# Gated products and layer one's sums held in their PSUM banks, and threshold and guard as one-input operations

## The chip, the cores and the metric

The kernel runs on one core of a Trainium2 chip, in float32 with TensorE's products taken from rounded parts. The metric is the device time of one execution in microseconds. Five engines work side by side and meet through semaphores: TensorE (PE in the rows, its weight loads PEld) multiplies matrices into PSUM, VectorE (DVE), ScalarE (ACT) and GpSimd (POOL) work elementwise, SyncE (SP) issues most transfers. TensorE's results land in PSUM banks, here of 512 float32 columns for each of 128 partitions. The lines named L... are those of the kernel before.

## The reference

Attention with a threshold, and then two layers of a feed-forward network over its output:

```python
# q, k, v: (4 batches, 8 heads, 576, 64); w_in (512, 2048), w_out (2048, 512), for each layer
scores = scale * q @ k.T
thresh = max(scores, axis=-1) - tau
attn = exp(where(scores >= thresh, scores, -1e9) - max)     # softmax over what is kept
attn = attn / (sum(attn) + 1e-09)
x = attn @ v                       # regrouped to 2304 tokens x 512
h = x @ w_in;  g = h * clip(h + 3, 0, 6) / 6;  x = g @ w_out        # layer one
h = x @ w_in2; g = max(h, 0) ** 2;             y = g @ w_out2       # layer two
```

## The kernel before, in words

**Products in three parts.** Every float32 factor is split into a rounded high part and the rest, a low part (`w_hi`, `w_lo`; `x_hi`, `x_lo`; `g_hi`, `g_lo`; `p_hi`, `p_lo`; k, q and v too). A product is then hi x hi + lo x hi + hi x lo, three matmuls into the same bank (`three`, L774 to L776). ScalarE writes each high part as a copy, and VectorE or GpSimd subtracts it from the source for the low part. GpSimd makes the low parts of the weights (L399), of k, q and v; VectorE those of x, g and the probabilities.

**Blocks and slots.** The 2304 tokens are five blocks of 384, 512, 512, 512 and 384. Block n passes through the two layers while the attention of block n+1 is made in the gaps. For each block there are four stages (layer one with the first and second half of the 2048 hidden columns, and layer two the same) of 16 slots each. A slot is one unit of 512 x 128 weights, twelve matmuls. In a stage, slots 0 to 7 (k below FC) make one group of 128 hidden columns each, in a bank of its own; slots 8 to 15 multiply the eight gated groups by the second matrix, two slots to a bank. There are three banks for all that (`bank`), taken in turn: group i uses bank i mod 3 and may start when group i-3 has given it up, which it does by raising `bank_free`.

**The way of a hidden group.** When slot k is done, ScalarE makes `act_t` from the bank (`gate`), VectorE multiplies it with the bank into `g_raw` in SBUF (`gated`, L641 and L644) and thereby frees the bank; ScalarE copies `g_raw` to `g_hi` (L510), and VectorE subtracts it from `g_raw` into `g_lo` two ticks after the slot (`lower_g`, L650). The sums of the second matrices go to `y_part` after the first half (L658). After the second half of layer one they become `y_new` in SBUF (L660), then `x_hi` and `x_lo` for layer two (`lower_y`, L671); after layer two they go to `y_out` (L665) and out.

**The attention.** A tile is 128 rows of queries against 576 keys. TensorE makes its scores (L744) in a pair of banks, VectorE takes the row maximum `top` (L589), and one operation makes two columns `edge` from it (L594): the negative scaled maximum for the exponential, and the threshold. ScalarE takes the exponential (L466), VectorE multiplies by the comparison with the threshold and sums the row into `total` (`mask`, L601). For a pair of tiles, VectorE adds the guard 1e-9 (`den`, L607) and inverts (`rinv`, L611); ScalarE scales (L473); TensorE turns the tile over (L754, L756) into `turned`, of which ScalarE and VectorE make `p_hi` (L482) and `p_lo` (L615, with a short second part at L620); then TensorE multiplies by v (`pv`). ScalarE moves one half over (`corr`), and VectorE adds the halves to `x_raw` (`add_halves`, L627).

**The order.** Each engine runs a list written out ahead by ticks. Ticks 0 to 30 are the head, in which block 0's 24 tiles pass through the attention alone, about one a tick (there the tiles use two pairs of banks in turn, the second one being `bank`). From tick LEAD = 31 on, each tick holds one slot of TensorE. Tables (`SCORE`, `TURN`, `VALUE`, `SPLIT_QK` and so on) tell in which tick each step of a tile or a head stands, and each engine's loop sets the order within a tick. An engine that waits holds up all that is behind it.

## Time and profile before

| | |
|---|---|
| median of 3 runs | 1158.98 us (1158.28 to 1159.07) |
| the profiled execution | 1161.63 us, its span 1159.8 us |
| TensorE busy | 1086.6 us, 94% |
| VectorE busy | 802.8 us, 69% |
| ScalarE busy | 783.6 us, 68% |
| GpSimd busy | 670.4 us, 58% |
| mean granted clock of TensorE | 0.973 of 2.4 GHz |
| chain that ended last | PE 73%, DVE 14%, issue 5%, ACT 4%, POOL 3% |

The span runs from the first to the last instruction; the execution's own time has some microseconds around it. A busy time is the union of an engine's operations. Matmuls overlap, so their mean duration is longer than the time between two starts. The clock is a share of full speed, so 0.50 is 1.2 GHz. In the chain, "issue" is time in which an engine waited for nothing that the profile shows. A row of the waits says who waited for whom, the total, how often, and the longest; PE and PEld can show the same event twice, so only PE's are used.

### The profile page before, as it was taken

The page shows a single profiled execution, that of the slowest core. Times are in us where ns is not written, and L with a number is a line of the kernel's source. Part 1 is how long each engine was busy: PE and PEld are TensorE (multiplying, and loading weights), DVE is VectorE, ACT ScalarE, POOL GpSimd, SP SyncE. Part 2 cuts the span into 40 slices and gives each one's busy share as a digit, 9 for nine tenths or more (in the row PEclk, how much of TensorE's full clock was granted, in tenths as well). Part 3 has the DMA queues.
Part 4 walks back from the last instruction along what each step waited for, and adds up shares of the span by engine and source line. Part 5 has one row for each costly group of instructions (what it writes and reads, how often), then busy time and mean ns, then how long its engine had stood idle before and what let it go on. Part 6 is the DMA issues. An engine that isn't in the chain of part 4 may idle for free.

```text
span 1159.8 us, 17479 instructions
## 1 busy us (share of the span) xinstructions
PE 1086.6 (94%) x5776; PEld 961.9 (83%) x5776; DVE 802.8 (69%) x1524; ACT 783.6 (68%) x1370; POOL 670.4 (58%) x658
## 2 busy tenths in 40 slices
PE   3676998899999999999999999999999999999998
PEld 3566898889898888788888788888888888899998
DVE  5886879787858787878486978684757775554433
ACT  4766878677757787767476767684757576555543
POOL 1333667657755676667464756476555654456564
PEclk9866999899999999999999999999999999999999
DMA  4121434433443343344433433344333323344442
GB/s 144 41 61 44 141 121 134 130 96 111 140 146 109 105 120 100 118 125 120 139 112 102 125 110 98 96 135 143 109 105 87 110 70 88 93 134 128 126 127 91
DMA packets 76842, 128.56 MB, mean 111 GB/s; under 512 B 8656, under 2 KB 26064, under 8 KB 76752
## 3 DMA queue, kind: packets, MB, share of 16 engines
q1 hardware_dynamic: 76320, 127.04, 37.5%
q8 instruction: 47, 0.77, 0.3%
q10 hardware_dynamic: 432, 0.39, 0.1%
q14 instruction: 43, 0.35, 0.1%
HBM read 122.68 MB, written 4.72 MB: 110 GB/s over the span
## 4 chain that ended last, share of the span: by engine, by line
PE 73%; DVE 14%; issue 5%; ACT 4%; POOL 3%; DMA 0%; ACTq 0%; POOLq 0%; DVEq 0%
PE bank L774 19%; PE bank L776 19%; PE bank L775 18%; PE scores L744 5%; PE turned L756 4%; PE pv L769 3%; PE pv L768 3%; DVE top L589 2%; DVE p_lo L615 2%; DVE g_lo L650 2%; DVE prob L601 2%; DVE den L607 2%; ACT prob L473 2%; DVE edge L594 1%; POOL w_lo L399 1%
## 5 line engine op out<-in xcount | busy, mean ns | idle before, releaser
L399 POOL TENSOR_TENSOR w_lo<-w_raw,w_hi 128x512 fp32r<-128x512 f32 x320 | 425.6, 1339 | 148.1 <-ACT w_hi L460 143.3
L774 PE MATMUL bank<-x_hi,w_hi 128*128 128x512 f32 (+1 forms) x640 | 240.7, 376 | 9.6 <-DVE x_lo L671 7.4
L774 PE MATMUL bank<-g_hi,w_hi 128*128 128x512 f32 (+1 forms) x640 | 240.0, 375 | 5.6 <-DVE g_lo L650 5.5
L776 PE MATMUL bank<-x_hi,w_lo 128*128 128x512 f32 (+1 forms) x640 | 237.4, 371 | 0.0
L776 PE MATMUL bank<-g_hi,w_lo 128*128 128x512 f32 (+1 forms) x640 | 236.8, 370 | 0.0
L775 PE MATMUL bank<-x_lo,w_hi 128*128 128x512 f32 (+1 forms) x640 | 236.8, 370 | 0.0
L775 PE MATMUL bank<-g_lo,w_hi 128*128 128x512 f32 (+1 forms) x640 | 236.2, 369 | 0.0
L460 ACT ACTIVATE w_hi<-w_raw 128x512 fp32r<-128x512 f32 x320 | 199.7, 626 | 42.0 <-PE bank L776 41.1
L406 POOL TENSOR_TENSOR above<-edge,top 128x2 f32<-128x2 f32 x72 | 25.5, 355 | 295.6 <-DVE edge L594 295.6
L650 DVE TENSOR_TENSOR g_lo<-g_raw,g_hi 128x512 fp32r<-128x512 f32 (+1 forms) x160 | 141.6, 885 | 30.6 <-ACT g_hi L510 30.1
L482 ACT ACTIVATE p_hi<-turned 128x640 fp32r<-128x640 f32 x144 | 100.9, 701 | 88.7 <-PE turned L756 87.8
L589 DVE TENSOR_REDUCE top<-scores 128x1 f32<-128x576 f32 x132 | 99.5, 754 | 85.4 <-PE scores L744 85.1
L466 ACT ACTIVATE prob<-scores,edge 128x576 f32<-128x576 f32 x132 | 97.4, 738 | 73.4 <-DVE edge L594 72.3
L774 PEld LDWEIGHTS bank<-x_hi,w_hi 128*128 128x128 f32 x640 | 121.5, 190 | 25.0 <-DVE x_lo L671 9.3
L774 PEld LDWEIGHTS bank<-g_hi,w_hi 128*128 128x128 f32 x640 | 120.7, 189 | 21.0 <-DVE g_lo L650 8.4
L776 PEld LDWEIGHTS bank<-x_hi,w_lo 128*128 128x128 f32 x640 | 120.9, 189 | 16.0
L601 DVE SCALAR_TENSOR_TENSOR prob<-scores,edge,prob 128x576 f32<-128x576 f32 x132 | 107.4, 814 | 38.2 <-ACT prob L466 37.2
L776 PEld LDWEIGHTS bank<-g_hi,w_lo 128*128 128x128 f32 x640 | 120.4, 188 | 15.9
L775 PEld LDWEIGHTS bank<-x_lo,w_hi 128*128 128x128 f32 x640 | 121.3, 190 | 12.9
L775 PEld LDWEIGHTS bank<-g_lo,w_hi 128*128 128x128 f32 x640 | 120.8, 189 | 12.8
L615 DVE TENSOR_TENSOR p_lo<-turned,p_hi 128x512 fp32r<-128x512 f32 x144 | 98.5, 684 | 45.0 <-ACT p_hi L482 44.6
L473 ACT ACTIVATE prob<-prob,flat,rinv 128x576 f32<-128x576 f32 x144 | 116.7, 860 | 17.2 <-DVE rinv L611 16.7
(66 smaller groups left out, 1832.3 us busy)
## 6 DMA issues: line engine op xcount, KB each, us to landing
w_raw<-weights SPq DMA_DIRECT2D x320, 256.0 KB, 2.8
k_raw<-k_in SPq DMA_DIRECT2D x64, 288.0 KB, 2.8
v_raw<-v_in SPq DMA_DIRECT2D x64, 160.0 KB, 2.2
yT<-y_out SPq DMA_DIRECT2D x12, 256.0 KB, 3.2
q_raw<-q_in SPq DMA_DIRECT2D x14, 192.0 KB, 3.0
q_raw<-q_in SPq DMA_DIRECT2D x16, 160.0 KB, 2.8
q_raw<-q_in SPq DMA_DIRECT2D x16, 128.0 KB, 2.7
q_raw<-q_in SPq DMA_DIRECT2D x16, 96.0 KB, 2.6
```

Source lines behind the costliest of these rows:

```text
L399: nc.gpsimd.tensor_tensor(w_lo[:, slot], w_raw[:, slot], f32(w_hi[:, slot]), ALU.subtract).then_inc(w_lo_ready, 1)
L460: nc.scalar.activation(w_hi[:, slot], w_raw[:, slot], ACT.Copy).then_inc(w_hi_ready, 1)
L466: nc.scalar.activation(prob[:, t % PROBS].rearrange("p (h s) -> p h s", h=2), scores_of(t), ACT.Exp, bias=edge[:, t % PROBS, 0:1], scale=S ...
L473: nc.scalar.activation(prob[:, i], prob[:, i], ACT.Identity, bias=flat[:, i:i + 1], scale=rinv[:, i:i + 1]).then_inc(prob_ready, 1)
L482: nc.scalar.activation(parts_of(t, p_hi, slice(0, FULL + 1)), turned_as(t, slice(0, P + FULL * P)), ACT.Copy).then_inc(p_hi_ready, 1)
L589: nc.vector.tensor_reduce(top[:, i:i + 1], scores_of(t), AX_XY, ALU.max).then_inc(top_ready, 1)
L601: nc.vector.scalar_tensor_tensor(out=e, in0=scores_of(t), scalar=edge[:, i, 1:2], in1=e, op0=ALU.is_ge, op1=ALU.mult, accum_out=total[:, i ...
L615: nc.vector.tensor_tensor(parts_of(t, p_lo, slice(0, FULL)), turned_as(t, slice(P, P + FULL * P)), f32(parts_of(t, p_hi, slice(1, FULL + 1 ...
L650: nc.vector.tensor_tensor(g_lo[:, k, size], g_raw[:, k % 2, size], f32(g_hi[:, k, size]), ALU.subtract).then_inc(g_lo_ready, 1)
L774: nc.tensor.matmul(out, w_hi[:, slot, i], moving_hi, start=first, stop=False)
L775: nc.tensor.matmul(out, w_hi[:, slot, i], moving_lo, start=False, stop=False)
L776: return nc.tensor.matmul(out, w_lo[:, slot, i], moving_hi, start=False, stop=last)
```

## The change

The gated product is written back into its own bank, and ScalarE's copy and VectorE's subtraction read it there; the bank is free when `g_lo` is made. Layer one's sums do the same, so `g_raw` and `y_new` go. A new semaphore each (`g_ready`, `y_ready`) tells ScalarE that the bank holds the product; `bank_free` now also tells TensorE that `g_lo` and `x_lo` are there. The threshold and the negative scaled maximum become two operations of one column with one SBUF tensor input each, and the guard's operands are three columns wide (the third column of `total` holds 1.0). Besides, the head has one tick more, the scores of later tiles are placed by a table of rooms, the split of a head's q and k stands one slot later, and within a tick some steps change places.

```diff
-LEAD = HEAD_TILES + 7
+LEAD = HEAD_TILES + 8
...
+def room(slot, block):
+    return [10, 8][block > 1] if slot % UNITS < FC else 10
...
+def score_ticks():
+    ticks = list(range(HEAD_TILES))
+    for block in range(1, len(BLOCKS)):
+        count = sum(JOBS[tile.job].block == block for tile in TILES)
+        rooms = [room(slot, block) for slot in range(58)]
+        place = 0
+        for i in range(count):
+            while sum(rooms[:place + 1]) * count <= i * sum(rooms):
+                place += 1
+            ticks.append(max(ticks[-1] + 1, LEAD + (block - 1) * SLOTS + place))
+    return ticks
...
-SPLIT_QK = [0 if h < 2 else SCORE[FINAL_TILE[h - 2]] + choose(FINAL_TILE[h-2], 1, 0) for h in range(HEADS)]
-SPLIT_V = [0 if h < 2 else VALUE[h - 2] + choose(FINAL_TILE[h-2], 3, 0) for h in range(HEADS)]
+SPLIT_QK = [0 if h < 2 else SCORE[FINAL_TILE[h - 2]] + choose(FINAL_TILE[h-2], 1, 1) for h in range(HEADS)]
+SPLIT_V = [1 if h < 2 else VALUE[h - 2] + choose(FINAL_TILE[h-2], 2, 0) for h in range(HEADS)]
...
             def upper_g(g, n, k):
-                act.wait_ge(bank_free, group_of(g) + 1)
-                nc.scalar.activation(g_hi[:, k, 0:BLOCKS[n]], g_raw[:, k % 2, 0:BLOCKS[n]],
+                act.wait_ge(g_ready, (g // UNITS) * FC + k + 1)
+                nc.scalar.activation(g_hi[:, k, 0:BLOCKS[n]], bank_of(group_of(g))[:, 0:BLOCKS[n]],
                                      ACT.Copy).then_inc(g_hi_ready, 1)
...
             def threshold(t):
                 i = t % PROBS
                 dve.wait_ge(top_ready, t + 1)
-                nc.vector.scalar_tensor_tensor(out=edge[:, i], in0=coef[:], scalar=top[:, i:i + 1], in1=shift[:],
-                                               op0=ALU.mult, op1=ALU.add).then_inc(edge_ready, 1)
+                nc.vector.tensor_scalar(edge[:, i, 1:2], top[:, i:i + 1], lag[:], None, ALU.subtract)
+                nc.vector.tensor_scalar(edge[:, i, 0:1], top[:, i:i + 1], -SCALE, None,
+                                        ALU.mult).then_inc(edge_ready, 1)
...
-                nc.vector.tensor_scalar(den[:, cols], total[:, cols], 1e-9, None, ALU.add).then_inc(den_ready, 1)
+                nc.vector.tensor_scalar(den[:, pair % (PROBS // 2)], total[:, pair % (PROBS // 2)], 1e-9, None,
+                                        ALU.add).then_inc(den_ready, 1)
...
             def gated(g, n, st, k):
-                out, product = g_raw[:, k % 2, size], bank_of(group_of(g))[:, size]
+                product = bank_of(group_of(g))[:, size]
                 dve.wait_ge(act_ready, (g // UNITS) * FC + k + 1)
                 if st < 2:
-                    nc.vector.scalar_tensor_tensor(out=out, in0=act_t[:, g % 2, size], scalar=1.0, in1=product,
-                                                   op0=ALU.min, op1=ALU.mult).then_inc(bank_free, 1)
+                    nc.vector.scalar_tensor_tensor(out=product, in0=act_t[:, g % 2, size], scalar=1.0, in1=product,
+                                                   op0=ALU.min, op1=ALU.mult).then_inc(g_ready, 1)
...
             def lower_g(g, n, k):
-                nc.vector.tensor_tensor(g_lo[:, k, size], g_raw[:, k % 2, size], f32(g_hi[:, k, size]),
-                                        ALU.subtract).then_inc(g_lo_ready, 1)
+                nc.vector.tensor_tensor(g_lo[:, k, size], bank_of(group_of(g))[:, size], f32(g_hi[:, k, size]),
+                                        ALU.subtract).then_inc(bank_free, 1)
...
-                    nc.vector.tensor_tensor(y_new[:, dm % 2, size], product, y_part[:, dm, size],
-                                            ALU.add).then_inc(bank_free, 1)
+                    nc.vector.tensor_tensor(product, product, y_part[:, dm, size], ALU.add).then_inc(y_ready, 1)
...
-                nc.vector.tensor_tensor(x2_lo[:, dm, size], y_new[:, dm % 2, size], f32(x2_hi[:, dm, size]),
-                                        ALU.subtract).then_inc(x2_ready, 1)
+                nc.vector.tensor_tensor(x2_lo[:, dm, size], bank_of(group_of(g))[:, size], f32(x2_hi[:, dm, size]),
+                                        ALU.subtract).then_inc(bank_free, 1)
...
-                            pe.wait_ge(g_lo_ready, (g // UNITS) * FC + f + 1)
+                            pe.wait_ge(bank_free, group_of(g - k) + f + 1)
```

In the order within a tick: on GpSimd in the head, v's low part comes first and q's and k's last. On ScalarE in the head, the exponential comes before v's high part and before x's; in the body, v's high part and `corr` come before x's and before the weights'. On VectorE in the head, `add_halves` comes behind the threshold; in the body, `lower_y` comes ahead of `lower_prob`, and `lower_x` ahead of `shares`.

VectorE's list at the end of block 0's second stage, before (`y_new` is the last sum of layer one, `x_lo` its low part for layer two):

```order
L607 TENSOR_SCALAR den<-total 128x2
L611 RECIPROCAL rinv<-den 128x2
L660 TENSOR_TENSOR y_new<-bank,y_part 128x384
L589 TENSOR_REDUCE top<-scores 128x1
L594 SCALAR_TENSOR_TENSOR edge<-coef,top,shift 128x2
L615 TENSOR_TENSOR p_lo<-turned,p_hi 128x4x128
L620 TENSOR_TENSOR p_hi<-turned,p_hi 64x128
L671 TENSOR_TENSOR x_lo<-y_new,x_hi 128x384
```

And the same place in the changed kernel's list of VectorE:

```order
L613 TENSOR_SCALAR den<-total 128x3
L618 RECIPROCAL rinv<-den 128x2
L667 TENSOR_TENSOR bank<-bank,y_part 128x384
L594 TENSOR_REDUCE top<-scores 128x1
L599 TENSOR_SCALAR edge<-top,lag 128x1
L600 TENSOR_SCALAR edge<-top 128x1
L677 TENSOR_TENSOR x_lo<-bank,x_hi 128x384
L622 TENSOR_TENSOR p_lo<-turned,p_hi 128x4x128
L627 TENSOR_TENSOR p_hi<-turned,p_hi 64x128
```

The sum stays in the bank, the guard is three columns wide, the edge is two operations, and `x_lo` stands ahead of the two operations on `turned`.

VectorE's list in the head, before, at a tick in which the two halves of a head's output are added (`x_raw`):

```order
L627 TENSOR_TENSOR x_raw<-pv,corr 64x384
L589 TENSOR_REDUCE top<-bank 128x1
L594 SCALAR_TENSOR_TENSOR edge<-coef,top,shift 128x2
L615 TENSOR_TENSOR p_lo<-turned,p_hi 128x4x128
L620 TENSOR_TENSOR p_hi<-turned,p_hi 64x128
```

And there in the changed kernel's list of VectorE:

```order
L594 TENSOR_REDUCE top<-bank 128x1
L599 TENSOR_SCALAR edge<-top,lag 128x1
L600 TENSOR_SCALAR edge<-top 128x1
L634 TENSOR_TENSOR x_raw<-pv,corr 64x384
L622 TENSOR_TENSOR p_lo<-turned,p_hi 128x4x128
L627 TENSOR_TENSOR p_hi<-turned,p_hi 64x128
```

The maximum and the edge, for which ScalarE's exponential waits, no longer stand behind the addition.

## Rows read from the trace of the kernel before

**Rows 1.** Windows: stretch, its length, busy time by engine (instructions), clock, DMA.

```profile
core 0: us, PE busy (x) PEld busy (x) DVE busy (x) ACT busy (x) POOL busy (x), PEclk, DMA share, GB/s
9.30:114.60 105.30, 69.57 (x293) 61.76 (x294) 78.51 (x181) 68.69 (x111) 34.75 (x51) 0.79 0.20 59
114.60:334.10 219.50, 201.38 (x1233) 194.45 (x1233) 167.53 (x330) 162.82 (x298) 146.74 (x147) 0.97 0.42 124
334.10:567.50 233.40, 230.33 (x1203) 192.66 (x1202) 176.25 (x329) 170.23 (x296) 148.59 (x145) 1.00 0.40 119
567.50:808.10 240.60, 237.03 (x1234) 200.12 (x1233) 177.73 (x329) 169.12 (x296) 147.99 (x144) 0.99 0.39 115
808.10:1156.90 348.80, 348.28 (x1822) 312.83 (x1820) 200.32 (x348) 209.04 (x363) 191.66 (x167) 1.00 0.37 107
...
224.20:231.00 6.80, 5.39 (x20) 5.24 (x21) 3.73 (x7) 2.64 (x6) 3.08 (x3) 0.50 0.58 168
```

**Rows 2.** Waits of TensorE from 114.6 us on: total us, times, longest.

```profile
PE bank L774 <- DVE x_lo L671: 7.4, 4, 4.0
PE bank L774 <- DVE g_lo L650: 5.5, 5, 2.7
PE turned L754 <- DVE p_hi L620: 3.7, 5, 1.5
PE pv L766 <- DVE p_hi L620: 3.3, 4, 1.8
```

**Rows 3.** VectorE's groups by form: busy us, mean ns, idle before, releaser.

```profile
L650 DVE TENSOR_TENSOR g_lo<-g_raw,g_hi 128x512 fp32r<-128x512 f32 x96 | 82.2, 857 | 9.8 <-ACT g_hi L510 9.5
L650 DVE TENSOR_TENSOR g_lo<-g_raw,g_hi 128x384 fp32r<-128x384 f32 x64 | 59.3, 927 | 20.8 <-ACT g_hi L510 20.6
L594 DVE SCALAR_TENSOR_TENSOR edge<-coef,top,shift 128x2 f32<-128x2 f32 x144 | 54.5, 379 | 5.1
L607 DVE TENSOR_SCALAR den<-total 128x2 f32<-128x2 f32 x72 | 46.1, 641 | 2.3
...
L665 DVE TENSOR_TENSOR y_out<-bank,y_part 128x512 f32<-128x512 f32 x12 | 8.3, 691 | 21.2 <-PE bank L776 21.0
...
L665 DVE TENSOR_TENSOR y_out<-bank,y_part 128x384 f32<-128x384 f32 x8 | 4.5, 558 | 14.1 <-PE bank L776 14.1
...
L581 DVE TENSOR_SCALAR shift<-tau_in 128x1 f32<-128x1 f32 x1 | 0.2, 154 | 5.5 <-DMA tau_in<-tau 5.5
```

**Rows 4.** ScalarE's groups by form.

```profile
L510 ACT ACTIVATE g_hi<-g_raw 128x512 fp32r<-128x512 f32 x96 | 60.1, 626 | 32.1 <-DVE g_raw L644 18.7 <-DVE g_raw L641 13.2
...
L506 ACT ACTIVATE act_t<-bank 128x512 f32<-128x512 f32 x48 | 28.2, 588 | 2.2 <-PE bank L776 2.1
```

**Rows 5.** Line 650 from 335 to 807 us: duration ns min/median/max.

```profile
L650 DVE TENSOR_TENSOR g_lo<-g_raw,g_hi x64: 669/685/1924, 340.9 to 785.6; 128x512 fp32r<-128x512 f32 x64
```

**Rows 6.** Timeline of VectorE before the longest wait: start us, us, instruction.

```profile
218.85 1.37 DVE L607 TENSOR_SCALAR den<-total 128x2 f32<-128x2 f32 x1
...
221.57 1.00 DVE L594 SCALAR_TENSOR_TENSOR edge<-coef,top,shift 128x2 f32<-128x2 f32 x1
...
222.76 0.69 DVE L615 TENSOR_TENSOR p_lo<-turned,p_hi 128x512 fp32r<-128x512 f32 x1 [0.19 <-ACT p_hi L482]
...
224.10 1.45 DVE L671 TENSOR_TENSOR x_lo<-y_new,x_hi 128x384 fp32r<-128x384 f32 x1 [0.36 <-ACT x_hi L515]
```

**Rows 7.** Timeline: two g_lo, and the slots that take their banks next.

```profile
181.52 1.63 DVE L650 TENSOR_TENSOR g_lo<-g_raw,g_hi 128x384 fp32r<-128x384 f32 x1
182.80 0.44 PE L774 MATMUL bank<-x_hi,w_hi 128*128 128x384 f32 x1 [0.48 <-POOL w_lo L399]
...
982.44 0.67 DVE L650 TENSOR_TENSOR g_lo<-g_raw,g_hi 128x512 fp32r<-128x512 f32 x1
983.05 0.39 PE L774 MATMUL bank<-x_hi,w_hi 128*128 128x512 f32 x1
```

**Rows 8.** Chain of waits in the head, 73 to 80 us: start us, us, what.

```profile
76.17 0.22 DVE edge L594
...
78.18 1.11 DVE den L607
```

More of the change, by code:

```diff
@@ L218, in build @@
         act_t = sb("act_t", [P, 2, 512])
-        g_raw = sb("g_raw", [P, 2, 512])
         g_hi = sb("g_hi", [P, FC, 512], F32R)
@@ L415, in _ @@
                 if tick < LEAD:
+                    for h in SPLIT_V_AT[tick]:
+                        lower_v(h)
                     if tick == LEAD - 3:
@@ L525, in _ @@
                 if tick < LEAD:
+                    if tick == LEAD - 3:
+                        for unit in range(3):
+                            upper_unit(unit)
                     for h in CORR_AT[tick]:
@@ L538, in _ @@
                         normalise(t)
+                    for t in EXP_AT[tick]:
+                        exponent(t)
+                    for h in SPLIT_V_AT[tick]:
+                        upper_v(h)
                     for chunk in CHUNK_AT[tick]:
                         upper_x(chunk)
-                    for t in EXP_AT[tick]:
-                        exponent(t)
                 else:
@@ L560, in _ @@
                         upper_unit(now[0] + 3)
-                    for h in SPLIT_V_AT[tick]:
-                        upper_v(h)
                     for t in NORM_AT[tick]:
@@ L686, in _ @@
                         first_head(tick)
-                    for h in ADD_AT[tick]:
-                        add_halves(h)
                     for t in TOP_AT[tick]:
@@ L691, in _ @@
                         threshold(t)
+                    for h in ADD_AT[tick]:
+                        add_halves(h)
                     for t in LOWER_AT[tick]:
```

81 lines of the change are left out of this document (34 added, 47 removed).

## The prediction

> **What bounds the kernel now.** I read the windows first [rows 1]: the reader is to see, stage by stage, how much of each stretch TensorE is idle and which clock it was granted. From the first product at 114.6 us on, TensorE is idle for 219.50 - 201.38 = 18.1 us in block 0, 3.1 in block 1, 3.6 in block 2 and 0.5 in the rest, 25.3 us in all, and the mean clock of 0.97 in block 0 and 0.99 in block 2 stands for stretches at 1.2 GHz; the one in the last row of the group, at 0.50, begins while TensorE stands in its longest stall. That is 0.03 x 219.5 = 6.6 us and at most 0.01 x 240.6 = 2.4 us (I take 1.7). So after the head the kernel is bound by TensorE, with some 34 us that can be had. The head (9.3 to 114.6) is another regime: TensorE is busy for 69.6 of 105.3 us at 0.79 of the clock, VectorE for 78.5, and the chain of waits there goes mostly through VectorE [rows 8].
>
> The waits come next [rows 2]. In the body TensorE waits for x_lo (7.4 us, four times), for g_lo (5.5) and in two places for p_hi (3.7 and 3.3): 19.9 of the 25.3 us end with VectorE. The forms of VectorE's work then show why it is late [rows 3]. Operations with two inputs in SBUF take longer than their equals with one input in PSUM: g_lo of 512 columns takes 857 ns and of 384 columns 927 ns, but y_out, the same kind of operation with a bank as first input, takes 691 and 558. That the narrower form is the slower one shows that size isn't the cause. The threshold (edge) takes 379 ns on the mean for two columns, the guard (den) 641, while a one-column operation took 154 (shift). Last, the timeline before the longest wait [rows 6].
>
> **g_lo and x_lo from the bank.** The low part's first input moves from g_raw in SBUF to the bank. Price from the bank: y_out's 691 and 558 ns [rows 3]. Saved: 96 x (857 - 691) = 15.9 us and 64 x (927 - 558) = 23.6 us, together 39.5 of the 800 us that VectorE is busy (the sum over the first five of [rows 1]). The twenty x_lo of layer one's sums are counted below, where they are waited for. The floor speaks the same way: a g_lo of 512 that met nothing took 669 to 685 ns [rows 5], so the bank itself is no cheaper and no dearer than SBUF to within 22 ns. The Trainium skill says otherwise (VectorE: DVE Perf Modes, the section on the TRN2 errata): a fixed 120 cycles with a source in PSUM against 58 in SBUF, 65 ns more; by it the saving would be an estimated 10 us smaller in all, while these rows put the difference at 22 ns at most.
>
> The product and the sum are now written into a bank. No row shows that on VectorE for this width; the nearest are the same operations with SBUF as output, so I take their times unchanged. The bounds are a write that costs as much more as the spread of the one-bank operations (about +-0.1 us on 180 operations, 18 us of VectorE's time either way, a fifth of which could reach TensorE). ScalarE's copy into g_hi now reads the bank: 626 ns before, and a plain function of a bank takes 588 [rows 4]. I count nothing; it is hidden as long as VectorE's queue is behind it, and the bounds are -0.04 to +0.04 us a product.
>
> **Threshold and guard.** One edge operation of 379 ns becomes two of one column. Each at the 154 ns of shift gives 308, so 144 x 71 ns = 10 us less on VectorE; but in the head, where it met nothing and cost 0.22 (last of [rows 8]; the one of 1.00 in [rows 6] met GpSimd), two cost 0.09 more: 24 x 0.09 = +2.1 us on the chain. The bounds: overlap of the two could bring this to zero, separate waits to twice that. The guard becomes three columns wide. If that keeps it from waiting for GpSimd as one column would, it costs 0.15 us for 0.64: 72 x 0.49 = 35 us. I take this; the other end, no saving at all, is a rival. With the 39.5 this makes 85 us, 11% of VectorE's time. In block 0 alone: 32 x 0.37 + 16 x 0.49 + 32 x 0.07 = 21.9 of 167.5 us, or 0.34 us for each of its 64 slots on the mean, and 0.7 us in a slot that has a product, a guard and a threshold together.
>
> **What of it reaches the end.**
> Step 1, x_lo: 7.4 us of waiting. The longest (4.0) is laid open in [rows 6]: ahead of the late x_lo stand a guard of 1.37, an edge of 1.00 and p_lo of 0.69, and x_lo itself takes 1.45. After the change: 0.15, 0.31, p_lo behind x_lo, and 0.56. That is 1.22 + 0.69 + 0.69 + 0.89 = 3.5 us and p_lo's short second part, so the wait goes nearly whole. The three others lose p_lo ahead of them and some 0.3 of x_lo's own time, against a mean of 1.1. I take -7.0 us.
> Step 2, g_lo and p_hi: 5.5 + 3.7 + 3.3 = 12.5 us in fourteen waits, 0.9 each. VectorE gains 0.34 to 0.7 us a slot and its backlog grows over two or more slots, so most short waits go and the long ones shrink: two thirds, -8.0. What is late next is w_lo of GpSimd and ScalarE's p_hi.
> Step 3, the clock: the 8.3 us at 1.2 GHz follow stalls that step 1 and 2 remove. I take -6.0.
> Step 4, the head. The chain there [rows 8] holds a guard of 1.11 us four times, of which this is one: 4 x 0.96 = -3.8. The second edge operation: +2.1. x_raw goes behind the threshold; on a chain that runs through VectorE it only changes places, nothing. Sum -1.7, and I keep +2 to -8 as its bounds, since each tick also turns on ScalarE's order.
> Step 5, the bank is held longer. TensorE's slot g now waits for g_lo of slot g-3, not for its product, and behind that wait stand all its matmuls, scores and transposes; ScalarE's and VectorE's next work waits for those. I laid g_lo's end against the start of the slot that takes the bank over, for all 160 products: in 10 of them g_lo ended later than 0.1 us ahead of that start. The first and the last of the ten are in [rows 7]: g_lo ends at 181.52 + 1.63 = 183.15, the slot begins at 182.80; and 983.11 against 983.05. Together they would cost 4.2 us at today's times. Since g_lo gets shorter by 0.17 to 0.37 and less late, I take +1.5 us.
> The rest (scores spread by the rooms in the slots, the split of q and k a slot later, one tick more in the head) moves work by a slot or less, and TensorE's list of operations is the same; nothing, covered by the slack of one slot that these steps have: a tile's scores are taken two or more slots after the split. If that cover went, one late split would cost about a wait of p_hi, 0.9 us.
>
> Sum: -7.0 - 8.0 - 6.0 - 1.7 + 1.5 = -21.2 us. The profiled execution took 1161.63 us (span 1159.8 and 1.8 around it); it becomes 1140.4. The median of the runs is 2.65 us under the profiled one, so 1137.8; I say 1138.
>
> **Rivals.**
> A guard that still waits: if a width of three is no remedy, den stays at 641 ns. The head loses its 3.8 us, the body a third of steps 1 and 2 (35 of 85 us of relief, some of it not near a wait), 5 us, and 2 us of the clock: 1149. For it: no row of this trace shows an odd width above one. Against it: only that shift with one column took 154, while GpSimd was idle, which proves little. The Trainium skill speaks for this rival (Advanced Engine Details and Errata, VectorE Performance Modes, 2x-2p requirements): the two-port mode is taken when the outermost counts are both even, or both odd above one and equal, and three against three is the latter. The price of it is the rival's, 1149.
> Relief that moves into VectorE's idle time: VectorE waits for ScalarE and TensorE as well, and the late step may be ScalarE's p_hi in its own order. Then step 2 gives nothing and step 3 half: 1138 + 8 + 3 = 1149. For it: ScalarE is as busy as VectorE in block 0 (162.8 and 167.5 us); against it: the waits name VectorE.
> Slower by the banks: if the operations on the bank made each release later against TensorE, the 160 pairs of step 5 give the price: added up, 11.9 us for 0.5 us later, 24.6 for 1.0, 39.9 for 1.25. It decides from about 0.9 us on, where it eats the whole gain; at 1.25 the time is 1138 - 1.5 + 39.9 = 1176. For it: most slots have but one to two microseconds. Against it: VectorE gets faster, and 0.9 us is more than a whole g_lo.
>
> **Numbers.** Forecast 0.60, guard that still waits 0.20, relief into idle time 0.12, slower by the banks 0.08. The likeliest is 1138. The low end takes all idle time and clock of the body (34) and the head's -8: 1159 - 42 = 1117. The high end leaves out the bank rival and takes in the other two with some of the head's bound: 1154. A difference under 0.2% (2.3 us) can't be told from none: faster 0.86, within it 0.05, slower 0.09.
>
> **What would show it.** g_lo at about 690 and 555 ns in every block, the last one too (now 927 on the mean); den near 0.16 and no more up to 1.4; two edge rows near 0.15; TensorE's wait for x_lo gone; block 0's window shorter by 10 us or more with the clock at 1.00; the head 2 to 4 us shorter. A wait of TensorE for g_lo at the first matmul of the slots 1 to 5 above some 4 us in sum would show step 5 wrong; den at 0.5 or more shows the second rival; g_lo above 0.8 shows step 1 and 2 wrong.

## The result, and the profile after

The changed kernel takes 1131.88 us on the median of four runs (1131.47 to 1132.1), the kernel before, measured beside it, 1158.77 (1158.28 to 1159.07). The ratio is 0.9768, with 95% between 0.9751 and 0.9785: 26.9 us less, where 21.2 had been forecast. The profiled execution took 1131.47 us, its span 1129.7.

The windows of the changed kernel, cut where its own blocks begin. The columns are those of [rows 1]: start and end, length, busy time of PE, PEld, DVE, ACT and POOL with the instructions, clock, DMA share, GB/s.

```profile
8.60:108.90 100.30, 65.83 (x293) 57.87 (x293) 75.81 (x205) 68.35 (x111) 34.42 (x52) 0.85 0.21 66
108.90:312.60 203.70, 195.17 (x1234) 188.77 (x1233) 150.44 (x362) 160.16 (x298) 137.15 (x146) 1.00 0.45 133
312.60:542.70 230.10, 229.42 (x1203) 192.79 (x1202) 164.80 (x361) 169.12 (x296) 138.65 (x145) 1.00 0.39 120
542.70:777.50 234.80, 234.80 (x1234) 198.50 (x1234) 159.83 (x361) 169.31 (x296) 136.64 (x144) 1.00 0.39 118
777.50:1126.70 349.20, 348.64 (x1821) 312.67 (x1820) 180.10 (x372) 207.74 (x363) 185.29 (x167) 1.00 0.36 107
```

Against [rows 1], the first product comes 5.7 us earlier (108.9 for 114.6), block 0 is 15.8 us shorter (203.7 for 219.5), block 1 3.3, block 2 5.8, and the rest 0.4 longer. That is the whole gain of the span. (The profiled execution of the kernel before lay 2.9 us above its median and that of the changed kernel 0.4 below, so the spans differ by 30.1 us and the medians by 26.9.) Block 2 has no idle TensorE left at all (234.80 of 234.80), and over the body 9.8 us of idling are left of 25.3. The clock is 1.00 in every block of the body, so the stretches at 1.2 GHz are gone too.

What TensorE still waits for from 108.9 us on (total us, times, longest), to lay beside [rows 2]:

```profile
PE turned L760 <- DVE p_hi L627: 2.3, 4, 1.0
PE pv L772 <- DVE p_hi L627: 2.2, 3, 0.9
PE bank L780 <- DVE g_lo L657: 2.1, 4, 0.9
PE scores L750 <- DVE prob L607: 2.0, 1, 2.0
PE bank L780 <- DVE x_lo L677: 0.8, 2, 0.5
```

x_lo falls from 7.4 to 0.8 us, g_lo from 5.5 to 2.1, the two p_hi from 7.0 to 4.5. No wait is longer than 2.0 us, where one of 4.0 stood before.

VectorE's groups by form in the changed kernel (busy us, mean ns, idle before, releaser), beside [rows 3]:

```profile
L657 DVE TENSOR_TENSOR g_lo<-bank,g_hi 128x512 fp32r<-128x512 f32 x96 | 65.5, 682 | 13.9 <-ACT g_hi L517 13.6
L657 DVE TENSOR_TENSOR g_lo<-bank,g_hi 128x384 fp32r<-128x384 f32 x64 | 35.4, 554 | 23.8 <-ACT g_hi L517 23.5
L613 DVE TENSOR_SCALAR den<-total 128x3 f32<-128x3 f32 x72 | 35.4, 492 | 2.0
L651 DVE SCALAR_TENSOR_TENSOR bank<-bank,act_t 128x512 f32<-128x512 f32 x48 | 32.9, 685 | 0.0
L599 DVE TENSOR_SCALAR edge<-top,lag 128x1 f32<-128x1 f32 x144 | 30.9, 214 | 5.1
L600 DVE TENSOR_SCALAR edge<-top 128x1 f32<-128x1 f32 x144 | 20.7, 144 | 0.0
```

g_lo costs 682 and 554 ns, where from SBUF it cost 857 and 927. The narrow form is again the shorter one. den is the line that does not fit: three columns take 492 ns on the mean, three times what a one-column operation takes. VectorE as a whole works 733.4 us instead of 802.8.

The place of the longest wait [rows 6], now some 11 us earlier (start us, us, instruction; idle before it in brackets):

```profile
213.55 0.21 DVE L599 TENSOR_SCALAR edge<-top,lag 128x1 f32<-128x1 f32 x1
213.68 0.14 DVE L600 TENSOR_SCALAR edge<-top 128x1 f32<-128x1 f32 x1
214.21 0.56 DVE L677 TENSOR_TENSOR x_lo<-bank,x_hi 128x384 fp32r<-128x384 f32 x1 [0.39 <-ACT x_hi L522]
214.69 0.68 DVE L622 TENSOR_TENSOR p_lo<-turned,p_hi 128x512 fp32r<-128x512 f32 x1
```

x_lo takes 0.56 us instead of 1.45 and stands ahead of p_lo, and VectorE even waits for ScalarE ahead of it. The two edge operations end 0.27 us after the first began, as the second starts 0.13 us after the first.

### The profile page after: what moved, and what is told of

Same layout as the page of the kernel before. It is cut to its first block, busy times and chain, and to the rows that moved or that the text cites. A ratio compares the mean times of both kernels' runs of the same rounds, so it can differ in the third digit from the quotient of the medians.

```text
span 1129.7 us, 17621 instructions
## 1 busy us (share of the span) xinstructions
PE 1073.9 (95%) x5776; PEld 950.6 (84%) x5776; DVE 733.4 (65%) x1666; ACT 778.1 (69%) x1370; POOL 632.8 (56%) x658
## 4 chain that ended last, share of the span: by engine, by line
PE 84%; DVE 9%; ACT 4%; issue 3%; DMA 0%; ACTq 0%; DVEq 0%
PE bank L780 22%; PE bank L782 21%; PE bank L781 21%; PE scores L750 6%; PE turned L762 5%; PE pv L774 3%; PE pv L775 3%; DVE top L594 2%; ACT prob L480 2%; PE turned L760 2%; DVE p_lo L622 1%; DVE prob L607 1%; PE pv L772 1%; DVE den L613 1%; DVE g_lo L657 1%
## 5 line engine op out<-in xcount | busy, mean ns | idle before, releaser
L406 POOL TENSOR_TENSOR w_lo<-w_raw,w_hi 128x512 fp32r<-128x512 f32 x320 | 412.3, 1296 | 170.4 <-ACT w_hi L467 166.3
L594 DVE TENSOR_REDUCE top<-scores 128x1 f32<-128x576 f32 x132 | 99.8, 756 | 107.8 <-PE scores L750 107.2
L413 POOL TENSOR_TENSOR above<-edge,top 128x2 f32<-128x2 f32 x72 | 14.0, 194 | 271.7 <-DVE edge L600 271.7
L781 PEld LDWEIGHTS bank<-g_lo,w_hi 128*128 128x128 f32 x640 | 120.3, 188 | 12.5
L607 DVE SCALAR_TENSOR_TENSOR prob<-scores,edge,prob 128x576 f32<-128x576 f32 x132 | 107.6, 815 | 30.1 <-ACT prob L473 28.2
L657 DVE TENSOR_TENSOR g_lo<-bank,g_hi 128x512 fp32r<-128x512 f32 (+1 forms) x160 | 100.9, 631 | 37.6 <-ACT g_hi L517 37.1
```

The costliest lines, as they stand in the source:

```text
L406: nc.gpsimd.tensor_tensor(w_lo[:, slot], w_raw[:, slot], f32(w_hi[:, slot]), ALU.subtract).then_inc(w_lo_ready, 1)
L594: nc.vector.tensor_reduce(top[:, i:i + 1], scores_of(t), AX_XY, ALU.max).then_inc(top_ready, 1)
L607: nc.vector.scalar_tensor_tensor(out=e, in0=scores_of(t), scalar=edge[:, i, 1:2], in1=e, op0=ALU.is_ge, op1=ALU.mult, accum_out=total[:, i ...
L657: nc.vector.tensor_tensor(g_lo[:, k, size], bank_of(group_of(g))[:, size], f32(g_hi[:, k, size]), ALU.subtract).then_inc(bank_free, 1)
L781: nc.tensor.matmul(out, w_hi[:, slot, i], moving_lo, start=False, stop=False)
```

## The experiments

The theory: shorter operations on VectorE end TensorE's stalls, above all g_lo and x_lo from the bank; the moves in the order count for nothing. The rivals: that the order is what gains; that the small operations are; that g_lo is long because of SBUF as such and not because of GpSimd. All times are medians of four or five runs, except one of a single run. They were measured in three sets, each beside the kernel before, whose median moved from 1158.36 to 1159.81 us between them. So a difference between kernels of two sets is good to about 1 us at best. In the last set (the split, the place of lower_y, the old formula and the two banks) it is less sure: single runs of the kernel before went from 1153.31 to 1161.73 us there, and an interval of the ratio reaches 2.7 us or more to either side.

### The order alone

On the kernel before, only the tables and the order in a tick are changed; every operation is as it was.

```diff
-LEAD = HEAD_TILES + 7
+LEAD = HEAD_TILES + 8
...
-SPLIT_QK = [0 if h < 2 else SCORE[FINAL_TILE[h - 2]] + choose(FINAL_TILE[h-2], 1, 0) for h in range(HEADS)]
+SPLIT_QK = [0 if h < 2 else SCORE[FINAL_TILE[h - 2]] + choose(FINAL_TILE[h-2], 1, 1) for h in range(HEADS)]
...
-SCORE = [score_tick(t) for t in range(len(TILES))]
+SCORE = score_ticks()
```

> The kernel before with only the new tables and the new order within a tick; products, sums, threshold and guard as before. Theory A (the gain comes from VectorE's operations getting shorter): the order gives 3 to 6 us, mostly at x_lo and in the head, so 1153 to 1156. Theory B (the order does most of it, since the waits were a matter of place): at least two thirds of the 27 us, so 1141 or less, and the head near the 108.9 us of the changed kernel.

Measured: 1146.36 us (1145.56 to 1147.18), ratio 0.9893 (0.988 to 0.9907), 12.3 us less. Its windows:

```profile
8.60:109.50 100.90, 66.27 (x292) 57.60 (x293) 76.57 (x182) 68.57 (x111) 34.13 (x52) 0.80 0.21 66
109.50:323.10 213.60, 197.14 (x1233) 190.69 (x1233) 164.88 (x330) 162.48 (x298) 145.87 (x146) 0.99 0.43 127
323.10:554.70 231.60, 229.87 (x1203) 192.79 (x1202) 175.85 (x329) 170.04 (x296) 148.25 (x145) 1.00 0.41 119
554.70:791.90 237.20, 234.80 (x1233) 198.54 (x1233) 169.87 (x329) 170.31 (x296) 145.53 (x144) 1.00 0.40 117
```

That lies between the two theories: twice what A allowed, and less than the two thirds of B. The head's gain is here (the first product at 109.5), and block 0 gets 5.9 us of its 15.8. So nearly half of the gain comes from what the prediction put at nothing, but for x_lo's place, which its step 1 counted. TensorE's waits from 109.5 us on, to lay beside [rows 2]:

```profile
PE pv L776 <- DVE p_hi L630: 6.4, 5, 2.0
PE bank L784 <- DVE g_lo L660: 5.9, 6, 2.4
PE turned L764 <- DVE p_hi L630: 4.8, 5, 2.1
...
PE bank L784 <- DVE x_lo L681: 1.5, 2, 1.3
```

The order alone takes x_lo's wait from 7.4 to 1.5 us, with every operation as it was; the waits for g_lo and p_hi don't fall. In the body 3.4 us are left at 1.2 GHz, of 17.0 before.

### The banks undone, and the banks alone

The first puts product and sum through SBUF again, in the changed kernel:

```diff
-                product = bank_of(group_of(g))[:, size]
+                out, product = g_raw[:, k % 2, size], bank_of(group_of(g))[:, size]
...
-                nc.vector.tensor_tensor(g_lo[:, k, size], bank_of(group_of(g))[:, size], f32(g_hi[:, k, size]),
-                                        ALU.subtract).then_inc(bank_free, 1)
+                nc.vector.tensor_tensor(g_lo[:, k, size], g_raw[:, k % 2, size], f32(g_hi[:, k, size]),
+                                        ALU.subtract).then_inc(g_lo_ready, 1)
```

> The changed kernel with product and sum through SBUF again, all else changed. Theory A (relief of VectorE): g_lo is back at 860 to 930 ns and the time at 1146 to 1150. Theory B (order): 1136 or less. Theory C (holding the banks costs something that the relief covers): g_lo slow, but TensorE's waits for banks gone, 1140 to 1144.

Measured: 1147.42 us, ratio 0.9903 (0.9889 to 0.9916). The banks are worth 15.5 us in the new order. Its g_lo by form:

```profile
L659 DVE TENSOR_TENSOR g_lo<-g_raw,g_hi 128x512 fp32r<-128x512 f32 x96 | 93.7, 976 | 11.8 <-ACT g_hi L519 11.5
L659 DVE TENSOR_TENSOR g_lo<-g_raw,g_hi 128x384 fp32r<-128x384 f32 x64 | 63.9, 998 | 21.6 <-ACT g_hi L519 21.4
```

The time is as theory A had it. But g_lo is longer than the 860 to 930 ns expected and than in the kernel before (857 and 927), although edge and guard are the new ones here. The second makes the same edit the other way, on the kernel before with its old order and its old edge and guard:

> The kernel before with product and sum kept in their banks, and nothing else changed: its tables, order, threshold and guard stay. Theory A (two separate gains that add up: 15.5 us from the banks, 12 from the order): 1141 to 1146. Theory B (the order is what lets the kernel bear the longer hold of the banks; without it TensorE waits for g_lo): 1150 or more, and TensorE's waits for g_lo above the 5.5 us of before.

Measured: 1144.36 us against 1159.81, ratio 0.9868 (0.9855 to 0.9882): 15.4 us less, as theory A had it, with g_lo at 683 and 554 ns. The gain is the same in either order. Order alone and banks alone add up to 12.3 + 15.4 = 27.7 us, against 26.9 for the whole change. By stretches, though, they don't add. The first four windows with the banks alone:

```profile
9.00:111.70 102.70, 64.63 (x292) 56.91 (x293) 78.29 (x181) 68.97 (x111) 34.54 (x51) 0.84 0.21 61
111.70:316.70 205.00, 196.04 (x1235) 189.14 (x1234) 154.94 (x330) 161.32 (x298) 139.00 (x147) 1.00 0.45 133
316.70:551.40 234.70, 229.58 (x1201) 192.56 (x1201) 170.56 (x329) 170.14 (x296) 137.62 (x145) 1.00 0.40 118
551.40:792.20 240.80, 236.84 (x1235) 199.94 (x1234) 170.99 (x329) 168.62 (x296) 137.62 (x144) 0.99 0.39 116
```

Block 0 is 14.5 us shorter than in [rows 1], block 1 and block 2 are 1.3 and 0.2 longer. With the order alone the three gained 5.9, 1.8 and 3.4. Together, in the changed kernel, block 0 gets less than the sum of both (15.8 for 20.4), and blocks 1 and 2 get more (3.3 for 0.5, 5.8 for 3.2). So that the whole comes near the sum of two parts is in part chance, and it doesn't prove that edge and guard are worth nothing. The next runs look at them. With the banks alone TensorE still waits for x_lo:

```profile
PE bank L771 <- DVE x_lo L668: 5.1, 4, 1.9
```

### The threshold undone

```diff
-                nc.vector.tensor_scalar(edge[:, i, 1:2], top[:, i:i + 1], lag[:], None, ALU.subtract)
-                nc.vector.tensor_scalar(edge[:, i, 0:1], top[:, i:i + 1], -SCALE, None,
-                                        ALU.mult).then_inc(edge_ready, 1)
+                nc.vector.scalar_tensor_tensor(out=edge[:, i], in0=coef[:], scalar=top[:, i:i + 1], in1=shift[:],
+                                               op0=ALU.mult, op1=ALU.add).then_inc(edge_ready, 1)
```

> The changed kernel with the threshold as one operation of two columns and two SBUF inputs again. Theory A (the waits for GpSimd in it count): edge at 350 to 400 ns on the mean with single ones over 1 us, time 1134 to 1137. Theory B (the second operation costs as much as the waits): within 1.5 us of 1131.9, the head shorter by 1 to 2 us and the body longer by as much.

Measured: 1134.43 us, ratio 0.9788 (0.9774 to 0.9801), edge at 313 ns on the mean, less than expected, with single ones up to 1333 (217 at the most in the changed kernel). The time is that of theory A: the two one-column operations are worth about 2.5 us. This is little, as the interval of the ratio overlaps that of the changed kernel. The order alone (old edge, old guard, no banks) and the banks undone (new edge, new guard) differ by only 1.1 us, and the one with the new operations is the slower. Without the banks, edge and guard gave nothing: of the 9.5 us that they saved VectorE, g_lo took back 6.4 (976 and 998 ns against 941 and 951 in the order alone, over its 160 operations).

### The guard: three columns, two, and one

The changed kernel with two columns instead of three:

```diff
-                nc.vector.tensor_scalar(den[:, pair % (PROBS // 2)], total[:, pair % (PROBS // 2)], 1e-9, None,
-                                        ALU.add).then_inc(den_ready, 1)
+                nc.vector.tensor_scalar(den[:, cols], total[:, cols], 1e-9, None, ALU.add).then_inc(den_ready, 1)
```

> The changed kernel with the guard two columns wide again. Theory A (three columns avoid a part of the waits for GpSimd): den from 492 to about 640 ns, time 1133 to 1136. Theory B (three wait like two, and the 492 of the changed kernel come from where GpSimd's work falls): den stays at 460 to 530 ns, time within 1 us of 1131.9.

Measured: 1131.83 us, ratio 0.9763 (0.975 to 0.9777), the same time as the changed kernel. The other way round, the guard becomes two operations of one column:

```diff
-                nc.vector.tensor_scalar(den[:, pair % (PROBS // 2)], total[:, pair % (PROBS // 2)], 1e-9, None,
+                two = pair % (PROBS // 2)
+                nc.vector.tensor_scalar(den[:, two, 0:1], total[:, two, 0:1], 1e-9, None, ALU.add)
+                nc.vector.tensor_scalar(den[:, two, 1:2], total[:, two, 1:2], 1e-9, None,
                                         ALU.add).then_inc(den_ready, 1)
```

> The changed kernel with the guard as two operations of one column each. Theory A (one column does not wait for GpSimd, two or three do): each 0.15 to 0.22 us with no long ones, 15 to 20 us less of VectorE's time, and 1129 to 1131. Theory B (any width waits): one of the two as long as now, 1132 or more.

Measured: 1127.1 us (1126.2 to 1128.5), ratio 0.972 (0.9706 to 0.9733), 4.8 us less than the changed kernel (5.6 by the ratios), and the fastest of all kernels. That is theory A, and more than it expected (1129 to 1131). Here are the guards of the three kernels by source line (duration ns min/median/max, first and last start). Three columns:

```profile
L613 DVE TENSOR_SCALAR den<-total x72: 149/312/1384, 16.7 to 969.5; 128x3 f32<-128x3 f32 x72
```

Two columns:

```profile
L612 DVE TENSOR_SCALAR den<-total x72: 149/318/1371, 17.1 to 970.8; 128x2 f32<-128x2 f32 x72
```

Two operations of one column:

```profile
L614 DVE TENSOR_SCALAR den<-total x72: 135/153/157, 17.3 to 965.0; 128x1 f32<-128x1 f32 x72
L615 DVE TENSOR_SCALAR den<-total x72: 135/144/147, 17.4 to 965.0; 128x1 f32<-128x1 f32 x72
```

Three and two columns have the same minimum, median and maximum to within 13 ns, and reach 1.4 us; one column never took more than 0.16. By the rule of the Trainium skill that the prediction named (Advanced Engine Details and Errata, VectorE Performance Modes, 2x-2p requirements), a width of three on both sides still takes the mode with two ports, as two columns do. The traces agree, in that the times are alike: 492 ns on the mean for three columns, 493 for two. Of the three widths only the count of one falls outside that rule, and it is the one without long operations.

### Is it SBUF, or GpSimd beside it?

The kernel before, in which GpSimd makes the low part of the weights for 128 of 512 columns only; the other columns of `w_lo` are set to zero once at the start.

```diff
-                nc.gpsimd.tensor_tensor(w_lo[:, slot], w_raw[:, slot], f32(w_hi[:, slot]),
+                nc.gpsimd.tensor_tensor(w_lo[:, slot, 0:1], w_raw[:, slot, 0:1], f32(w_hi[:, slot, 0:1]),
                                         ALU.subtract).then_inc(w_lo_ready, 1)
```

> The kernel before with GpSimd making the low part of only the first quarter of each unit of weights (128 of 512 columns; the rest is set to zero once at the start, so that part of the computation is left out). Theory A (g_lo is long because it waits for GpSimd's operation): from SBUF as before, but 690 to 730 ns at 512 columns and 560 to 620 at 384, single ones still up to 1.9 us beside the low parts of k. Theory B (a second input in SBUF is slow by itself): 850 to 930 ns as before.

Measured: 1137.93 us in one run. VectorE's g_lo and GpSimd's w_lo by form:

```profile
L652 DVE TENSOR_TENSOR g_lo<-g_raw,g_hi 128x512 fp32r<-128x512 f32 x96 | 73.1, 762 | 11.5 <-ACT g_hi L512 11.0
L652 DVE TENSOR_TENSOR g_lo<-g_raw,g_hi 128x384 fp32r<-128x384 f32 x64 | 38.4, 601 | 21.1 <-ACT g_hi L512 20.9
...
L401 POOL TENSOR_TENSOR w_lo<-w_raw,w_hi 128x128 fp32r<-128x128 f32 x320 | 152.3, 480 | 316.5 <-ACT w_hi L462 312.3
```

g_lo still reads two tensors in SBUF, but with GpSimd's operations at 480 ns it takes 762 and 601 ns for 857 and 927. The excess over the bank's price (682 and 554) falls from 175 to 80 ns and from 373 to 47. At 512 columns that is above the 690 to 730 that theory A expected, at 384 inside its range. So this operation on SBUF is not dear by itself; it is dear while GpSimd works.

The trace of the kernel before says the same operation by operation. The 94 edge operations that no operation of GpSimd overlaps took 220 to 223 ns, the 50 others up to 1430. The 16 g_lo of 512 columns without one took 683 to 694, the 80 others up to 1924. All 41 guards that took over 0.4 us began while GpSimd was at work. In the changed kernel 74 of the 96 g_lo of 512 columns have an operation of GpSimd beside them, and none takes more than 693.

The kernel with the short w_lo is 21.9 us under the kernel before, but that isn't all VectorE's: the work that is left out is GpSimd's own, and TensorE waits for it too.

### The head's order alone

On the kernel before, only LEAD, SPLIT_V and the order within the head's ticks:

```diff
-LEAD = HEAD_TILES + 7
+LEAD = HEAD_TILES + 8
...
-                    for h in ADD_AT[tick]:
-                        add_halves(h)
                     for t in TOP_AT[tick]:
...
                         threshold(t)
+                    for h in ADD_AT[tick]:
+                        add_halves(h)
```

> The kernel before with only the head's part of the new order (one tick more, v's split a tick earlier, the order within a tick of the head). Theory A (the head gains by itself): the first product at 109 to 110 us as with the whole order, time 1152 to 1155, the body as before. Theory B (the head's gain is not the order's): the first product at 113 us or later.

Measured: 1154.67 us, ratio 0.9962 (0.995 to 0.9975): 4.4 us less by the ratio, 5.1 by the medians. Its first two windows:

```profile
8.60:108.40 99.80, 65.25 (x292) 57.12 (x293) 76.12 (x182) 68.66 (x112) 33.80 (x52) 0.85 0.22 67
108.40:328.80 220.40, 201.62 (x1233) 194.91 (x1233) 169.09 (x330) 163.06 (x298) 146.42 (x146) 0.97 0.42 123
```

The head is 5.5 us shorter than [rows 1] (99.8 for 105.3), with TensorE busy for 4.3 us less at 0.85 of the clock in place of 0.79; block 0 stays as it was (220.4 for 219.5). Here are the guards of the head in the kernel before, and then in this one (duration ns min/median/max), both two columns wide:

```profile
L607 DVE TENSOR_SCALAR den<-total x12: 169/194/1097, 17.2 to 102.1; 128x2 f32<-128x2 f32 x12
```

```profile
L607 DVE TENSOR_SCALAR den<-total x12: 169/180/432, 17.2 to 96.5; 128x2 f32<-128x2 f32 x12
```

The guards of 1.1 us (four of them, 1.07 to 1.10) are gone, with the guard itself unchanged: the edit moves GpSimd's low parts of v, q and k within the tick, and ScalarE's steps. The changed kernel's head is no shorter (100.3), and it is 100.4 both with the old edge and with a guard that never waits. So the new forms of guard and edge show no worth in the head, and the order accounts for its gain. Its size is less sure than one profile makes it look: the first product comes at 108.0 to 110.5 us in the eleven kernels with the new order of the head, and at 111.4 to 114.6 in the three without. Which of the head's moves does it was not tried apart.

### The pieces of the body's order

The split of q and k, back by one slot in the changed kernel (the head's value is the same in both):

```diff
-SPLIT_QK = [0 if h < 2 else SCORE[FINAL_TILE[h - 2]] + choose(FINAL_TILE[h-2], 1, 1) for h in range(HEADS)]
+SPLIT_QK = [0 if h < 2 else SCORE[FINAL_TILE[h - 2]] + choose(FINAL_TILE[h-2], 1, 0) for h in range(HEADS)]
```

> The changed kernel with the split of q and k back in the slot of the last scores that read them (in the body); TensorE's and VectorE's lists are the same. Theory A (the later split keeps ScalarE from standing still at the split until TensorE is through with the scores, 15.5 us in all before, and the body's part of the order's gain is this): 1136 to 1140, and ScalarE's wait of k_hi for the scores back at 10 us or more. Theory B (the body's gain comes from x_lo's place and the scores' spread): within 1.5 us of 1131.9.

Measured: 1137.05 us (1135.22 to 1138.03), ratio 0.9816 (0.9793 to 0.984): the slot is worth 5.2 us. By the windows of its profile, block 0 is 2.9 us longer than in the changed kernel, block 1 0.4 and block 2 1.7; 1.6 more stand in the head, at a clock of 0.80 for 0.85, with the same work there. What waits in this kernel (the changed one has no row of the first kind, and 9.4 us in the second):

```profile
ACT k_hi L450 <- PE scores L750: 15.6, 15, 2.1
...
POOL k_lo L388 <- ACT k_hi L450: 19.4, 12, 2.8
```

ScalarE makes k_hi in a buffer that TensorE's scores of the head two before still read, as two buffers are taken in turn. In the same slot as its last scores ScalarE stands for up to 2.1 us, and all that is queued behind it there, p_hi and the exponentials; a slot later the scores are done. In this kernel TensorE's longest wait is one of 2.9 us for x_lo.

The slot does a second thing, though. It also moves GpSimd's low part of k, and with it what the guard meets:

```profile
L613 DVE TENSOR_SCALAR den<-total 128x3 f32<-128x3 f32 x72 | 47.9, 665 | 2.0
```

The same guard of three columns takes 665 ns here and 492 in the changed kernel, 12.5 us more of VectorE's time. Of its long ones (over 0.4 us) 18 of 38 have k's low part running on GpSimd when they begin, in the changed kernel 3 of 31. At the price of the run with one-column guards (4.8 us for 18.9 us less of VectorE) that would be an estimated 3 of the 5.2 us. How the gain divides between ScalarE's stand and the guard was not tried apart.

The place of lower_y, behind lower_prob again:

```diff
+                    for t in LOWER_AT[tick]:
+                        lower_prob(t)
                     before = slot_of(tick - 1)
...
-                    for t in LOWER_AT[tick]:
-                        lower_prob(t)
```

> The changed kernel with x_lo of layer one's sums behind the two operations on the turned tile again. Theory A (this place is worth what my step 1 gave it): TensorE's wait for x_lo back at 3 to 5 us, time 1135 to 1137. Theory B (with the shorter operations it is no longer needed): within 1.5 us of 1131.9.

Measured: 1131.54 us (1130.77 to 1133.0), ratio 0.9772 (0.9749 to 0.9795), no difference that can be told. TensorE waits 2.8 us for x_lo in four places instead of 0.8 in two, and the time doesn't show it.

The old formula for the ticks of the scores:

```diff
+    return LEAD + (block - 1) * SLOTS + (t - here[0]) * BUSY_SLOTS // len(here)
...
-SCORE = score_ticks()
+SCORE = [score_tick(t) for t in range(len(TILES))]
```

> The changed kernel with the old formula for the ticks of the scores. It moves tiles by one slot at the most in blocks 2 to 4. Theory A (no gain from it): within 1.5 us of 1131.9. Theory B (a part of the order's gain): 1133.5 or more, with block 1's and 2's stretches longer by 1 us or more together.

Measured: 1134.05 us (1133.35 to 1134.69), ratio 0.9791 (0.9765 to 0.9817): about 2 us, at the limit of what can be told. The windows point the same way: blocks 1 and 2 are 1.4 and 1.2 us longer, as theory B asked.

### How much the third bank covers

The changed kernel with two banks, so that slot g waits for g_lo of slot g-2:

```diff
-BANKS = 3
+BANKS = 2
```

> The changed kernel with two banks in turn instead of three, which takes one slot of slack from each wait for a bank. It measures what a hold that is too long costs. Sum over the changed kernel's 160 pairs: half of them have less than 2.05 us of slack and a slot lasts 2.1 to 3.7 us, so most of the 160 waits open: 0.5 to 2 us each, 80 to 300 us in all, 1210 to 1430. If it stays under 1160, the hold of the banks was no danger and my rival of the banks was priced too high.

Measured: 1278.96 us (1277.77 to 1281.1), ratio 1.1045 (1.1014 to 1.1076). TensorE's waits over the whole span:

```profile
PE bank L780 <- DVE g_lo L657: 88.4, 73, 2.1
PE turned L760 <- DVE p_hi L627: 21.3, 18, 3.0
PE bank L780 <- issue: 17.0, 16, 1.8
```

The time is inside the expected range. The third bank is worth 147 us here, of which 88.4 are the wait for a bank held until g_lo is made, in 73 places. With three banks it is 2.1 us in four. So this wait is not free; it lies in the slack of the third bank. What two banks would cost when the product alone holds them, as in the kernel before, was not measured; the 147 us are the price of the missing bank with this hold, and not of the hold.

## Why the prediction was right, and where its steps missed

The forecast of 1138 us (1117 to 1154) held the time, and the likeliest case, a relief of VectorE that ends TensorE's stalls, took place. But that the sum came out near is partly luck: terms missed on both sides.

**The sum.** The body was forecast at -19.5 us (steps 1, 2, 3 and 5) and the windows of the two profiles give -24.5; the head was forecast at -1.7, and the first product came 5.7 us earlier.

**The price of g_lo**: 39.5 us saved was the forecast, 141.5 - 100.9 = 40.6 was measured, in every block. The fixed cost for a PSUM source that the prediction quoted from the Trainium skill (VectorE: DVE Perf Modes, TRN2 errata) would have made it an estimated 10 us less, and the trace disagrees: g_lo of 512 from the bank took between 669 and 693 ns in blocks 1 and 2, from SBUF 669 at the least and 685 in the middle [rows 5]. A product written into its bank costs 685 ns, within the bound, and ScalarE's copy from the bank 593 for 626 [rows 4].

**Steps 1 to 3**, 21.0 us for stalls and clock. Against [rows 2], x_lo's wait fell by 6.6 us (forecast 7.0), those for g_lo and p_hi by 5.9 (forecast 8.0), and the clock is 1.00 throughout (6.0 of 8.3 us forecast; the windows show nothing left). In the runs, the banks alone gave 15.4 us, so the mechanism is shown for them. How the gain falls to the steps is not as forecast. The wait for x_lo (step 1) went mainly by the order: 1.5 us are left with the order alone and 5.1 with the banks alone, where x_lo reads the bank but the guards stay long (600 ns). Yet its place ahead of p_lo, on which step 1 counted, shows no worth by itself in the changed kernel. And the clock (step 3) comes back almost whole by either part: 3.4 us of the body at 1.2 GHz with the order alone and 3.4 with the banks alone, for 17.0 before.

**The guard of three columns is the step that failed.** "I take this" was 0.15 us for 0.64, 35 us of VectorE's time and 3.8 us of the head. It took 0.49, and as much with two columns; single ones still reach 1384 ns. The fall from 641 to 492 isn't the width's: the order alone, with two columns, brought it to 410, and three columns with the old split took 665. Where GpSimd's work falls decides. The mechanism of the first rival was the true one. (The sign that the prediction set for it, 0.5 or more, was just missed with 0.492, as the order had shortened the guard too.) Its time of 1149 was not true, because other terms of the sum were too small. In the head the loss didn't show either, since the order had taken the long guards away. A guard that never waits is worth 4.8 us: block 0 takes 201.1 us in place of 203.7 then, block 1 228.7 for 230.1, and the head stays at 100.4.

**The edge** was sized at 10 us of VectorE's time at 308 ns for two operations. The rows of the first and second sum to 358, but they overlap and take 0.27 us together, so the lower bound of the prediction ("overlap of the two") is nearer. It gives about 2.5 us of the end.

**Step 4, the head** forecast -1.7 us and came to -5.7. Its terms were all missed. The guard's saving did come, but by the order and not by the width: the four long guards are gone with two columns as well. The edge's +2.1 didn't: the head is 100.4 us with the old edge and 100.3 with the new. The order was put at nothing ("it only changes places"), and the head's order alone gives 5.5 us in its profile, at least some of it by those guards. How much x_raw's place gives is not known.

**Step 5, the bank held longer**, forecast +1.5 us. TensorE waits for g_lo 2.1 us in four places, under the 4 us named as the sign against it, and that includes waits for g_lo as an operand. Laid out again over the 160 pairs as for [rows 7], none is under 0.1 us now (before, ten were); the smallest slack is 0.15 us, the median 2.04.

**"The rest: nothing" is the second step that failed**, and the larger one. The order is worth 12.3 us alone. Of it the split of q and k a slot later is worth 5.2, the head 4.4, the rooms 2.2; the three make 11.8, though two of them were measured by undoing them in the changed kernel, and each is uncertain by one to three microseconds. "TensorE's list of operations is the same" holds for what it does and not for when: by the rooms, 947 of its 5776 places hold another matmul. The prediction looked at what the split feeds (the scores, two slots later) and found slack. What the slot gives is on the other side: the buffer that the split writes to has to be free, and ScalarE stood for that, 15.5 us in 14 places in the kernel before (15.6 in 15 with the split put back). That wait is ScalarE's; I had read TensorE's waits only. Nor did it ask what the slot does to GpSimd's low part of k, which the guard then meets less often.

**The other rivals.** Relief that moves into VectorE's idle time would have left the p_hi waits; they fell from 7.0 to 4.5, and the banks gave three quarters of what steps 1 to 3 asked for. It holds in small: without the banks, edge and guard gave nothing. Slower by the banks: with three banks no; the gain needs the third one.

**What stays open.** Why g_lo from SBUF gets longer (976 ns) as edge and guard get shorter is not settled. It doesn't meet GpSimd's work more often: 142 of the 160 overlap one of its operations in the kernel before, 143 with the order alone, 142 with the banks undone. Those that do, only last longer (890, 995 and 1043 ns on the mean at 512 columns). And the parts don't strictly add: order and banks together leave edge and guard about nothing (27.7 against 26.9), while undoing the edge costs 2.5. The moves on ScalarE in the body, and lower_x ahead of the guard, were not tried apart.

## What to carry to other kernels

Where an elementwise operation with two inputs in SBUF takes longer at a smaller size, look at which engine runs beside it, not at its own size. Let one input stay in PSUM, as long as the trace shows slack before that bank's next use, and let a tiny operation handle one column at a time even if it takes two of them. When a step is moved, look at both its ends: at who waits for its result, and at what it waits for to write, with the waits of its own engine and not only those of the engine that sets the time. And look at what it will then run beside: here an order alone made the same guards shorter.

## What was unexpected of the hardware

- Interference costs both sides. GpSimd's w_lo is an operation that the change doesn't touch; its mean fell with the changed kernel from 1339 to 1296 ns, and stayed at 1322 in the same kernel with product and sum through SBUF.

The changed kernel, GpSimd by form:

```profile
L406 POOL TENSOR_TENSOR w_lo<-w_raw,w_hi 128x512 fp32r<-128x512 f32 x320 | 412.3, 1296 | 170.4 <-ACT w_hi L467 166.3
```

With the banks undone:

```profile
L408 POOL TENSOR_TENSOR w_lo<-w_raw,w_hi 128x512 fp32r<-128x512 f32 x320 | 420.4, 1322 | 156.4 <-ACT w_hi L469 151.7
```

- An operation on 3 columns can last 1384 ns, when g_lo of 512 columns with one bank as input never took above 693.
- Two one-column operations in a row on VectorE overlap: the second begins 0.13 us after the first, which is on record with 0.21.
- TensorE's busy time in the head differs with the clock: with the head's new order it worked 65.3 us there at a mean of 0.85, before 69.6 at 0.79. The head's length hardly follows: with the whole order alone it was 100.9 us at 0.80.
